# Three changes of schedule in an attention and feed-forward kernel: a split of T1 two products later, a third layer norm in the first block, and one more block by sums with kept weights from the first block on

**Profile.** One profiled execution on the slowest core, in us unless ns is written; L12 is line 12 of the kernel. 1 busy time (PEld: TensorE's weight loads), 2 busy tenths in 40 slices (PEclk: granted clock), 3 DMA queues, 4 the chain that ended last, 5 costly groups with the idle time before them and its releaser, 6 DMA issues.

```text
span 1649.6 us, 27374 instructions
## 1 busy us (share of the span) xinstructions
PE 1597.7 (97%) x9698; PEld 1415.4 (86%) x9698; DVE 1288.7 (78%) x1934; ACT 819.4 (50%) x1727; POOL 598.4 (36%) x506
## 2 busy tenths in 40 slices
PE   9999988899999999999999999999999999999998
PEld 7766666689988889999999999988898989999998
DVE  6887788865578898978766879897889896776667
ACT  5777887852344444434433435445445443443333
POOL 5666778821043333511220125244323351122201
PEclk9999999999999999999999999999999999999999
DMA  4222343224455337552355365534643754334551
GB/s 123 72 70 86 89 126 111 91 92 135 153 198 206 139 132 253 172 188 96 127 175 195 101 238 176 191 137 150 222 175 128 260 172 162 92 114 151 172 172 68
DMA packets 92310, 243.68 MB, mean 148 GB/s; under 512 B 10160, under 2 KB 41008, under 8 KB 92176
## 3 DMA queue, kind: packets, MB, share of 16 engines
q1 hardware_dynamic: 92176, 241.94, 43.9%
HBM read 162.07 MB, written 79.82 MB: 147 GB/s over the span
## 4 chain that ended last, share of the span: by engine, by line
PE 73%; DVE 6%; issue 2%; ACT 1%; DVEq 0%; ACTq 0%
PE mm_ps L1021 33%; PE mm_ps L1030 26%; PE mm_ps L1040 9%; DVE h_lo L1418 1%; DVE w_hl L1382 1%; DVE acc L1456 1%; PE mm_ps L975 1%; DVE make_a L1414 1%; PE sc_ps L1052 1%; PE sc_ps L1062 1%; PE sc_ps L962 1%; PE mm_ps L954 1%; PE sc_ps L996 0%; DVE ht L1434 0%; DVE ht L1439 0%
## 5 line engine op out<-in xcount | busy, mean ns | idle before, releaser
L1021 PE MATMUL mm_ps<-in_hi,w_hl 128*128 128x448 f32 x2016 | 593.5, 368 | 10.1 <-DVE ht L1439 9.8
L1030 PE MATMUL mm_ps<-h_hi,w_hl 128*128 128x448 f32 x1596 | 468.3, 367 | 2.1 <-DVE h_lo L1418 1.0
L1021 PEld LDWEIGHTS mm_ps<-in_hi,w_hl 128*128 128x128 f32 x2016 | 379.6, 188 | 44.2 <-DVE w_hl L1382 11.4
L1021 PE MATMUL mm_ps<-in_lo,w_hl 128*128 128x448 f32 x1008 | 369.2, 366 | 0.0
L1030 PEld LDWEIGHTS mm_ps<-h_hi,w_hl 128*128 128x128 f32 x1596 | 299.7, 188 | 29.8 <-issue 5.2
L1030 PE MATMUL mm_ps<-h_lo,w_hl 128*128 128x448 f32 x798 | 291.8, 366 | 0.0
L1456 DVE TENSOR_TENSOR acc<-mm_ps,acc 128x1344 f32<-128x1344 f32 (+1 forms) x135 | 206.3, 1530 | 50.0 <-PE mm_ps L1030 49.7
L855 POOL TENSOR_TENSOR w_s<-w_raw 128x384 f32<-128x384 f32 x76 | 93.3, 1244 | 410.3 <-DMA w_raw<-in_w 321.8
L1176 ACT ACTIVATE w_hl<-w_raw 128x384 fp32r<-128x384 f32 (+1 forms) x362 | 177.0, 500 | 123.1 <-PE mm_ps L1030 68.0
L1382 DVE TENSOR_TENSOR w_hl<-w_raw,w_hl 128x384 fp32r<-128x384 f32 (+1 forms) x362 | 218.1, 609 | 0.5 <-ACT w_hl L1176 0.3
L1021 PEld LDWEIGHTS mm_ps<-in_lo,w_hl 128*128 128x128 f32 x1008 | 190.0, 189 | 14.4
(11 more groups left out here) (119 smaller groups left out, 2358.0 us busy)
## 6 DMA issues: line engine op xcount, KB each, us to landing
w_raw<-in_w SPq DMA_DIRECT2D x76, 768.0 KB, 5.3
w_kept<-w_hl SPq DMA_DIRECT2D x140, 384.0 KB, 3.2
w_hl<-w_kept SPq DMA_DIRECT2D x140, 384.0 KB, 3.9
qk<-in_qkv SPq DMA_DIRECT2D x23, 448.0 KB, 4.1
acc<-xres SPq DMA_DIRECT2D x6, 1344.0 KB, 10.3
qt_raw<-in_q_t SPq DMA_DIRECT2D x24, 224.0 KB, 2.9
v<-in_qkv SPq DMA_DIRECT2D x24, 224.0 KB, 2.6
xnrm<-st_n SPq DMA_DIRECT2D x24, 224.0 KB, 2.0
```

Source lines behind the costliest of these rows:

```text
L1021: last = nc.tensor.matmul(bank(q), w[a][:, c * P:(c + 1) * P], x[:, k, c], start=k not in ONTO and c == 0 and p == 0, stop=c == HC - 1 and ...
L1030: last = nc.tensor.matmul(bank(q, d), w[a][:, d * P:(d + 1) * P], form(x, k)[:, m], start=k not in SUMMED_ONTO and m == 0 and p == 0, stop ...
```

**Timings so far.**

| what | value |
|---|---|
| median of 3 executions | 1655.82 us (1655.35 to 1657.61) |
| profiled execution, its own time | 1651.38 us |
| its span | 1649.6 us |
| PE busy | 1597.7 us (97%), 9698 matmuls |
| DVE busy | 1288.7 us (78%) |
| ACT busy | 819.4 us (50%) |
| POOL busy | 598.4 us (36%) |
| DMA | 243.68 MB, mean 148 GB/s |

**Computes.**

```python
# attention: 4 batches, 12 heads, 448 positions, 64 per head; rmsnorm of q and k; then
attn = softmax(scale * q_n @ k_n.T);  x = attn @ v          # heads side by side: (4, 448, 768)
# first feed-forward part
xn = (x - mu) / np.sqrt(var + 1e-06) * g_ln
x = x + np.maximum(xn @ w_ch1, 0.0) @ w_ch2                 # 768 -> 3072 -> 768
# second feed-forward part: a mix of rank 32 over the positions, then the same shape
u = x + ((x.transpose(0, 2, 1) @ U) @ V).transpose(0, 2, 1)
out = u + np.maximum(u @ w_ch1b, 0.0) @ w_ch2b
```

**Change tried.** By-sums goes on from block 1 of stage 0 rather than block 2. The split weights of each stage's first block are stored in stages 0 and 2 and fetched in stages 1 and 3 too. The third weight buffer is first loaded at product 24 instead of 42, and the layer norm of the last six pairs, which has to be done before it, moves from products 20 to 35 (every third) to products 8 to 18 (every second). The split of T1 (the input of P5 in the second matrix, a difference of two rectified pairs) moves from two to four products after its subtraction.

```diff
-    FIRST_KEPT, SUMS_FROM, THIRD_FROM = 1, (2, 0, 0, 0), 42
+    FIRST_KEPT, SUMS_FROM, THIRD_FROM = 0, (1, 0, 0, 0), 24
...
-        third = run[0] >= number["G", 0, 2 * SUMS_FROM[0], P1]
+        third = run[0] >= number["S", 0, SUMS_FROM[0], (P1, 0)]
...
-            for k, sub, cut in ((P1, None, g1), (P5, g1, g1 + 2), (P3, None, m0), (P6, m0, m0 + 1),
+            for k, sub, cut in ((P1, None, g1), (P5, g1, g1 + 4), (P3, None, m0), (P6, m0, m0 + 1),
                                 (P7, m0 + 2, m0 + 4), (P2, None, m0 + 6), (P4, m0 + 8, m0 + 10)):
...
-    LN3 = 20
+    LN3, LN3_STEP = 8, 2
...
         def ln3_pair(q):
-            return NP_ - PB + (q - LN3) // 3 if LN3 <= q < LN3 + 3 * PB and (q - LN3) % 3 == 0 else None
+            return NP_ - PB + (q - LN3) // LN3_STEP if q in range(LN3, LN3 + LN3_STEP * PB, LN3_STEP) else None
...
-                        if n + 3 < Q and stored(n + 3):
-                            store_split(n + 3)
+                        for q in (range(4) if n == 0 else range(n + 3, min(n + 4, Q))):
+                            if stored(q):
+                                store_split(q)
```

**After the run.** The edit hardly moved the run time (-0.47%).

| | before | changed kernel |
|---|---|---|
| median, nine executions each | 1654.40 us | 1647.51 us |
| profiled execution, its own time | 1651.38 us | 1648.23 us |
| its span | 1649.6 us | 1646.4 us |
| matmuls | 9698 | 9680 |
| DMA | 243.68 MB | 262.56 MB |

The ratio is 0.9953, with a 95% interval of 0.9933 to 0.9974: 0.47% faster, 6.9 us by the medians. Timed a second time, beside the last experiment, it was 0.9971 (0.9959 to 0.9982).

A forecast was written before the change was run, and what follows sets the result against it. The prediction took TensorE, through its matmuls and waits, as the limit from 347 us on. 1655.8 - 3.7 (fewer matmuls) - 8 (later split) = 1644.1, plus 1 us for returning waits: 1645 us, range 1639 to 1651.

The forecast's parts named there:

- TensorE is the limit: Feed-forward part, from 347 us on: TensorE is busy nearly all the time, so its matmuls and what holds it count.
- One more block by sums: Block 1 of stage 0: 144 matmuls become 126, 18 fewer at 0.207 us each, saving 3.7 us.
- The later split of T1: Matmuls of L1021 waiting for VectorE's add of P5: moving the split two products later removes 8 of 9.8 us.
- set 1 us aside: Allowance in the sum for waits that come back, 1 us, raising 1644.1 to 1645 us.
- The feared counter-effect: Moved split waits for ScalarE, delays VectorE's next two adds; TensorE waits some 1 us in 20 blocks: 1662 us; slower 0.06.
- The 28 more stores and 28 more fetches: Split weights of first blocks, fetched in stages 1 and 3: transfers fit in the DMA time, gain counted as 0.
- The earlier third layer norm: Layer norm moved earlier only to make room for the third weight buffer: counted as 0.

The follow-up runs named there:

- the last experiment: The changed kernel with the mix's first load in stages 1 and 2 waiting only for the two stores of xres it needs: 1646.73 us, 0.9959 of the kernel before.

**Why the prediction was right, and where it was not.**

The forecast was 1645 us within 1639 to 1651 and clearly faster; measured were 1647.51 us and 0.47% faster. Its gain was too large: 10.8 us were forecast and 6.9 us measured. Of these 3.9 us only 2.5 show in the time, which is luck: the kernel before, 1655.8 us in the three executions that the forecast started from, had a median of 1654.4 us in nine. The main cause of the outcome is the later split of T1, the difference of two hidden tiles that is the input of product P5: alone on the kernel before it gave 1647.59 us against 1652.78, and with it taken back out of the changed kernel the rest left 1655.63 us, slower than before. Storing and fetching the split weights of each stage's first block gave back a part of the whole: without it the changed kernel takes 1642.15 us.

- **TensorE is the limit, and only what it issues or waits for counts: right.** The fetched weights took 11.8 us of VectorE's busy time out of the 30 us from 655 to 685 us, around the start of stage 1, and TensorE, which was full there before with 51 matmuls in 10 us, gained nothing.
- **One more block by sums saves 18 matmuls at 0.207 us, 3.7 us: the count is right, the size too large.** The page shows 9698 matmuls before and 9680 after. In three pairs of traces that differ by this block, from the first matmul of the feed-forward part to the first of stage 1, it saved 1.5 us (329.2 to 327.7, no first block's weights kept), 2.1 us (329.3 to 327.2, kept) and 1.0 us (331.2 to 330.2, from the kernel before to the change with T1's split in its old place, which keeps these weights as well). A part of the reason is in the spacing: the 144 matmuls of the block's plain second matrix took 29.18 us, 0.203 us each, and where the block goes by sums its products run at 0.207 us (63 in 13.03 us). The medians can't size this term: they give 5.4 us for it without the kept weights, most of which the traces put into another stage, and nothing with them (1647.58 us with the block plain, 1647.51 with it by sums).
- **The later split of T1 takes 8 of the 9.8 us of waits for the add of P5: right in mechanism, and right in the net of the waits; both halves were larger.** Alone on the kernel before, the later split took 9.4 us of this wait away, and 2.2 us came back as waits of the half products, where the prediction set 1 us aside: 7.2 us of waits less, against 7 forecast. The time fell by 5.2 us (0.9964, whose interval of 0.9949 to 0.9979 is 3.5 to 8.4 us). In its trace it was 8.2 us ahead at the first matmul of stage 3 and lost 5.4 us in stage 3 by a wider spacing of the matmuls (0.207 instead of 0.203 us), which no wait explains. That VectorE, put off by two products, runs later into the half products is a likely reason for the waits that came back: those for its adds to acc rose from 0.3 to 0.9 us. The rest, by "issue", has no releaser in the profile. The feared counter-effect was that the split in its new place waits for ScalarE and holds the next adds, 1 us of TensorE in each of 20 blocks. The wait of VectorE is in the changed kernel's trace, 0.73 us at one of these places, but TensorE's wait for the add of P5 stayed at 0.4 us in all.
- **"The 28 more stores and 28 more fetches" of split weights "fit in the DMA time": wrong; this step failed.** It was stated without a figure for the place where they go out; the page's mean share of the DMA was 44% of the span. The fetches for the first block of stage 1 fall at the end of stage 0, where the twelve stores of xres and two loads of raw weights go out as well; from 675 to 685 us the share was 0.95, against 0.53 before. The first loads of xa, the tiles on which the rank-32 mix works, came late in stages 1 and 2, TensorE waited 5.4 us in three places, and after the longest of these waits the clock fell for another 1.5 us. In the time this costs 3 to 6 us (0.9935 without the kept first blocks, 0.9953 and 0.9971 with them). In the traces it is 6.7 us from the first matmul of the feed-forward part to the first of stage 3 (983.6 to 990.3 us); of the 7.9 us between the whole spans, 1.3 us lie ahead of that part and are not counted here. The forecast's 1645 us counted this part as free; the kernel without it took 1642.15 us.
- **The earlier third layer norm costs nothing: nothing speaks against it**, as no wait of TensorE stands there in the changed kernel; it was only run together with the block by sums.

That the load of xa is late by the other transfers around it, and not only by the semaphore on which it waits, is shown: given its own semaphore and issued 4.6 us sooner, it released TensorE 0.9 us sooner. How much of this is due to transfers ahead of it and how much to those right behind it is not shown. The Trainium skill, "DMA: Bandwidth & Descriptors", section "Queues, rings and completion order", says that on each DMA engine descriptors are consumed in ring order and that the semaphore increment lands only after every earlier write of that engine. The trace agrees as far as it goes: issued sooner, with fetches and weight loads still on their way ahead of them, the two loads landed after 7.4 us (median), where the median load of xa in the same run lands in 2.8 us.

**What to carry to other kernels.**

An average DMA share of 44% did not tell that the new transfers would find 0.95 where they were issued; look at the share in the 10 us where they will be issued, and at which small load, needed soon, stands behind them. When an engine off the limit is late only at one place, moving one operation of it can be worth more than removing work from the limit: moving one split by two products gave 5.2 us, removing 18 matmuls 1.0 to 2.1 us. But count what the moved operation meets where it lands. Relief of an engine is worth only the waits for it in that very stretch. Parts of a change that came together should be timed apart: here one was a loss that took back 3 to 6 of some 10 us. And where medians of single steps don't add up, compare the traces stage by stage: here they put most of a supposed gain into a stage that the step leaves as it is.

**What the runs showed of the hardware.**

The granted clock of TensorE could fall from its upper to its lower level after a single wait of 2 to 3 us in an otherwise full engine. In the changed kernel it did so after 2.78 us, in its second run after 2.62 us; in the kernel before it did so after the longest wait for the add of P5, 2.00 us:

```profile
1249.13 0.45 PE L1021 MATMUL mm_ps<-in_hi,w_hl 128*128 128x448 f32 x1 [2.00 <-DVE ht L1439]
...
1251.07 0.95 PE L1021 MATMUL mm_ps<-in_hi,w_hl 128*128 128x448 f32 x2
1251.82 0.58 PE L1021 MATMUL mm_ps<-in_lo,w_hl 128*128 128x448 f32 x1
1252.19 0.95 PE L1021 MATMUL mm_ps<-in_hi,w_hl 128*128 128x448 f32 x2
```

Three matmuls start in 1.12 us there (1251.07 to 1252.19), and 0.62 us at the upper level (692.24 to 692.86 above). Other waits of 2.02 us (changed kernel, 1017 us) and 2.37 us (its second run, 1018 us) had no fall behind them, so the length of the wait alone doesn't decide. Each of the three falls cost about 1.5 us. In the attention, where no wait of TensorE is over 1.6 us and all kernels issue the same 3288 matmuls, five of the eight traces have a fall or two, and the feed-forward part starts 1.3 to 2.6 us later in them. The five are those of the kernels that keep the first blocks' weights; whether that is chance is not shown. The Trainium skill, "TensorE: Matmul & The Clock Gate", Part 1, says that a monitor sets the clock to one of two levels by how busy the engine has been recently; the rows agree in having two spacings, 0.37 and 0.207 us.

At the upper level, too, the same matmuls can stand at two spacings for hundreds of microseconds: 126 took 25.54 us in stage 3 of seven traces and 26.04 us in that of the eighth, with no wait and a granted clock of 1.00 in both. Over the stage this is 5.4 us, as much as some of the steps timed here. What decides between them stays open.
